# The second MLP's inner layer by seven block products per pair of token tiles, its stage unrolled and reordered

**Profiler page.** How to read it: one execution, slowest core, us unless ns; L and a number is a source line. 1 busy time by engine, 2 the same in 40 slices (tenths; PEclk the granted TensorE clock), 3 DMA queues, 4 the chain that set the end, 5 groups by cost and what they waited for, 6 DMA issues and landing times.

```text
span 843.3 us, 13042 instructions
## 1 busy us (share of the span) xinstructions
PE 813.6 (96%) x4520; PEld 691.5 (82%) x4520; DVE 536.2 (64%) x1022; ACT 401.8 (48%) x896; POOL 339.1 (40%) x370
## 2 busy tenths in 40 slices
PE   5878899999999999999999999999999999999997
PEld 4666788888888888888888799999998888888886
DVE  6999686696965766875765341434445666666664
ACT  5979676675755654656645423514202222222222
POOL 6899487767654654655445122403200000000000
PEclk8989999999999999999999999999999999999999
DMA  6622357658566455355353375334200000000000
GB/s 168 179 63 66 109 182 258 227 199 270 179 217 201 129 182 184 112 189 174 125 160 129 128 283 194 129 128 129 88 1 14 26 25 24 13 25 25 25 13 37
DMA packets 67479, 105.62 MB, mean 125 GB/s; under 512 B 29024, under 2 KB 40288, under 8 KB 67168
## 3 DMA queue, kind: packets, MB, share of 16 engines
q1 hardware_dynamic: 67120, 104.85, 38.2%
q10 hardware_dynamic: 304, 0.05, 0.0%
HBM read 83.38 MB, written 21.50 MB: 124 GB/s over the span
## 4 chain that ended last, share of the span: by engine, by line
PE 87%; DVE 7%; ACT 2%; DMA 1%; POOL 1%; SPq 1%; issue 1%; POOLq 0%; ACTq 0%
PE banks L1463 23%; PE banks L1475 22%; PE banks L1533 12%; PE banks L1605 12%; PE banks L1439 5%; PE banks L1412 5%; PE banks L1362 3%; DVE pt_lo L1099 2%; PE banks L1594 2%; PE banks L1368 1%; DVE neg_max L1081 1%; PE banks L1429 1%; DMA q_raw<-in_q_t 1%; DVE k_lo L1043 1%; SPq L552 1%
## 5 line engine op out<-in xcount | busy, mean ns | idle before, releaser
L1475 PE MATMUL banks<-g_hi,wr 128*128 128x512 f32 (+1 forms) x640 | 196.2, 375 | 0.8 <-issue 0.4
L1475 PEld LDWEIGHTS banks<-g_hi,wr 128*128 128x128 f32 x640 | 118.5, 188 | 15.8 <-POOL g_lo L730 0.8
L1463 PE MATMUL banks<-xc_hi,wr 128*128 128x512 f32 x384 | 130.7, 401 | 0.0
L712 POOL TENSOR_SCALAR prob<-prob,inv_sum,gate_all 128x576 f32<-128x576 f32 (+2 forms) x144 | 106.4, 749 | 39.7 <-DVE inv_sum L1092 39.7
L1475 PE MATMUL banks<-g_lo,wr 128*128 128x512 f32 (+1 forms) x320 | 117.6, 367 | 0.0
L730 POOL TENSOR_TENSOR g_lo<-gu,g_hi 128x512 fp32r<-128x512 f32 x48 | 63.7, 1326 | 119.3 <-ACT g_hi L857 119.1
L815 ACT ACTIVATE pt_hi<-banks 128x512 fp32r<-128x512 f32 x144 | 71.6, 519 | 51.8 <-PE banks L1412 50.1
L790 POOL TENSOR_TENSOR st<-st 128x1 f32<-128x1 f32 x18 | 9.9, 549 | 209.1 <-DVE st L1277 209.1
L1099 DVE TENSOR_TENSOR pt_lo<-banks,pt_hi 128x512 fp32r<-128x512 f32 x144 | 81.7, 586 | 8.1 <-ACT pt_hi L815 7.0
L808 ACT ACTIVATE prob<-banks,neg_max 128x576 f32<-128x576 f32 (+2 forms) x144 | 78.2, 549 | 14.7 <-DVE neg_max L1081 11.1
L1463 PEld LDWEIGHTS banks<-xc_hi,wr 128*128 128x128 f32 x384 | 72.7, 189 | 14.3
(11 more groups left out here) (130 smaller groups left out, 1768.7 us busy)
## 6 DMA issues: line engine op xcount, KB each, us to landing
wr<-split_w SPq DMA_DIRECT2D x96, 512.0 KB, 3.4
split_w<-wr SPq DMA_DIRECT2D x32, 512.0 KB, 4.2
k_raw<-in_k_t SPq DMA_DIRECT2D x16, 288.0 KB, 3.2
out<-o SPq DMA_DIRECT2D x18, 256.0 KB, 2.0
q_raw<-in_q_t SPq DMA_DIRECT2D x16, 256.0 KB, 2.8
vm_raw<-in_v_main SPq DMA_DIRECT2D x16, 256.0 KB, 3.4
wr_raw<-in_w_in SPq DMA_DIRECT2D x16, 256.0 KB, 3.9
wr_raw<-in_w_out SPq DMA_DIRECT2D x16, 256.0 KB, 3.7
```

Of the source, the lines that this page charges most:

```text
L712: pool.tensor_scalar(pr, pr, inv_sum[i % 2][:, columns(t, h)], gate, ALU.mult, ALU.mult).then_inc(prob_done, 1)
L1463: mm = pe.matmul(out_bank, w[:, a, k], x[:, k], start=(i == 0), stop=(i == 3 * KC - 1))
L1475: mm = pe.matmul(out_bank, w[:, a, k], g, start=(i == 0), stop=(i == 11))
```

**Timings so far.**

| | before |
|---|---|
| time, median of 3 runs | 844.0 us (843.87 to 844.92) |
| profiled execution, span | 843.3 us |
| second MLP after the first one's end | from 631.83 us to the end |
| TensorE busy in 640 to 820 us | 20.00 of every 20.00 us |
| VectorE busy in 640 to 820 us, per 20 us | 12.29 to 14.20 us |
| granted TensorE clock in 640 to 820 us | 1.00 |
| TensorE busy in the last 23 us | 18.89 us |

**Task.**

```python
x = attention(q, k, v, M_prev, z_prev, beta)        # causal softmax attention mixed with a memory term, (2304, 512)
h = x @ moe_w_in                                    # (2304, 2048)
x = (h * sigmoid(h)) @ moe_w_out                    # (2304, 512)

h = x @ moe2_w_in                                   # second MLP, inner layer: (2304, 512) @ (512, 1024)
e = np.exp(h - h.max(-1, keepdims=True))
solu = h * (e / (e.sum(-1, keepdims=True) + 1e-9))
mu, var = solu.mean(-1, keepdims=True), solu.var(-1, keepdims=True)
ln = (solu - mu) / np.sqrt(var + 1e-6) * g_ln
out = ln @ moe2_w_out                               # (2304, 1024) @ (1024, 512)
```

**Modification.** For two tiles at a time the inner layer is a 2 by 2 block product (rows: the two tiles; depth: halves of 256; columns: halves of 512), made with seven block products in Winograd's order and not eight. Each block product is six matmuls of 512 columns. The sums of weights are made once, during the first MLP's last stage, by VectorE; some are stored to DRAM and loaded back into memory that is free later. The sums of tokens are made per pair by GpSimd, which also makes their low parts; ScalarE makes the high parts. VectorE combines the seven products into four blocks of -h while it takes the minimum, so the separate row maximum goes, as do VectorE's two token splits. `u2` and the turned parts have two buffers. The loops are unrolled, with a new order on each engine; `EARLY` goes from 29 to 30 and the whole first pair is made there.

```diff
+PRODUCTS = [("p1", 0), ("p6", 1), ("p7", 2), ("p5", 3), ("p2", 0), ("p3", 3), ("p4", 2)]
...
+                if unit == NM * NC + NW + 9:
+                    sp.wait_ge(w2i_split, 3)
+                    sp.dma_start(split_t[:, 0:2], t12_hi_first[:].bitcast(F32)).then_inc(t_stored, 16)
+                    sp.dma_start(split_t[:, 2:5], t_lo_first[:].bitcast(F32)).then_inc(t_stored, 16)
+                if unit == NM * NC + NW + 11:
+                    sp.wait_ge(t_stored, 32)
+                    sp.dma_start(w2_out_raw[:], w2_out).then_inc(w2o_in, 16)
                 load_w(unit)
+            sp.wait_ge(h_done, HALL)
+            sp.dma_start(t12_hi[:, 1].bitcast(F32), split_t[:, 1]).then_inc(t_in[1], 16)
+            sp.dma_start(t12_lo[:, 1].bitcast(F32), split_t[:, 3]).then_inc(t_in[1], 16)
+            sp.dma_start(t3_lo[:].bitcast(F32), split_t[:, 4]).then_inc(t_in[2], 16)
+            sp.dma_start(t12_hi[:, 0].bitcast(F32), split_t[:, 0]).then_inc(t_in[0], 16)
+            sp.dma_start(t12_lo[:, 0].bitcast(F32), split_t[:, 2]).then_inc(t_in[0], 16)
...
+            def a_sums(p):
+                if p >= 2:
+                    pool.wait_ge(h2_done, product_at(p - 2, "p4"))
+                    pool.wait_ge(y_added, adds(BALL - 1))
+                elif p == 1:
+                    pool.wait_ge(yb_done, b3_index(3, 0, 1) + 1)
+                else:
+                    pool.wait_ge(x_done, len(PARTS) * NP)
+                    pool.wait_ge(y_added, adds(b_index(0, 3, KC - 1)))
+                first, second = slice(0, 2), slice(2, 4)
+                top, low, raw = 2 * p, 2 * p + 1, a_raw[p % 2]
+                s1, s2, s3, s4 = [raw[:, P_SLOT[x]] for x in ("p5", "p6", "p7", "p3")]
+                pool.tensor_tensor(s1, y_tile(low, first), y_tile(low, second), ALU.add).then_inc(a_summed, 1)
+                pool.tensor_tensor(s3, y_tile(top, first), y_tile(low, first), ALU.subtract).then_inc(a_summed, 1)
+                pool.wait_ge(a_summed, 4 * p + 1)
+                pool.tensor_tensor(s2, s1, y_tile(top, first), ALU.subtract).then_inc(a_summed, 1)
+                pool.wait_ge(a_summed, 4 * p + 3)
+                pool.tensor_tensor(s4, y_tile(top, second), s2, ALU.subtract).then_inc(a_summed, 1)
...
+            power(0)
+            for p in range(NPT):
+                if p + 2 < NPT:
+                    a_sums(p + 2)
+                power(2 * p + 1)
+                if p + 2 < NPT:
+                    for part in range(3):
+                        a_low(p + 2, part)
+                if p + 1 < NPT:
+                    power(2 * p + 2)
...
+            def keep_p1(p):
+                act.wait_ge(h2_done, product_at(p, "p1"))
+                if p:
+                    act.wait_ge(c_out, out_at(p - 1, C21_OUT))
+                act.activation(common[:], bank[0], ACT.Copy).then_inc(p1_kept, 1)
...
+            def softmax(n):
+                p, par = divmod(n, 2)
+                act.wait_ge(c_out, out_at(p, C21_OUT if par else C12_OUT))
+                if n == 1:
+                    act.wait_ge(yb_done, b3_index(3, 2, 1) + 1)
+                if n >= 2:
+                    act.wait_ge(u_done, n - 1)
+                act.activation(e2[par][:], u2[p % 2][:, par], ACT.Exp, bias=st[:, par, 2:3], scale=-1.0,
+                               accum_out=st[:, par, 3:4]).then_inc(exp2, 1)
...
+            for p in range(NPT):
+                if p:
+                    result(2 * p - 1)
+                if p + 1 < NPT:
+                    keep_p1(p + 1)
+                ln_high(2 * p)
+                if p + 2 < NPT:
+                    for part in range(3):
+                        a_high(p + 2, part)
+                if p + 1 < NPT:
+                    result(2 * p)
+                ln_high(2 * p + 1)
+                if p + 1 < NPT:
+                    softmax(2 * p + 2)
+                    softmax(2 * p + 3)
+                else:
+                    result(2 * p)
+            result(NTILE - 1)
...
+            def t_sum(n):
+                if n == 0:
+                    dve.wait_ge(w2i_in, 16)
+                    dve.wait_ge(yb_done, B3)
+                b11, b12, b21, b22 = [w2_in_raw[:, k:k + 2, f:f + 512] for k, f in ((0, 0), (0, 512), (2, 0), (2, 512))]
+                t1, t2, t3 = [t_raw[:, i] for i in range(3)]
+                if n == 2:
+                    dve.wait_ge(t_summed, 1)
+                if n == 3:
+                    dve.wait_ge(t_summed, 3)
+                to, a, b = ((t1, b12, b11), (t3, b22, b12), (t2, b22, t1), (b12, b21, t2))[n]
+                dve.tensor_tensor(to, a, b, ALU.subtract).then_inc(t_summed, 1)
...
-            def split_y(n, par):
-                src = x_t[:].rearrange("p (k n) -> p k n", k=KC)[:, :, bass.ds(n * P, P)]
-                dve.tensor_copy(y_hi[:, par], src).then_inc(y_hi_done, 1)
-                dve.wait_ge(y_hi_done, n + 1)
-                dve.tensor_tensor(y_lo[:, par], src, y_hi[:, par].bitcast(F32), ALU.subtract).then_inc(y_split, 1)
...
-                dve.tensor_reduce(st[:, par, 2:3], h2, AX.XY, ALU.max, negate=True).then_inc(max2, 1)
...
+            def share(p):
+                dve.wait_ge(h2_done, product_at(p, "p6"))
+                dve.wait_ge(p1_kept, p + 1)
+                dve.tensor_tensor(common[:], bank[1], common[:], ALU.add).then_inc(c_out, 1)
+            def share_low(p):
+                dve.wait_ge(h2_done, product_at(p, "p7"))
+                dve.wait_ge(c_out, out_at(p, U2_OUT))
+                if p >= 2:
+                    dve.wait_ge(ln_turned, 2 * (2 * p - 2))
+                dve.tensor_tensor(u2[p % 2][:, 1, 512:1024], bank[2], common[:], ALU.add).then_inc(c_out, 1)
+            def c22(p):
+                dve.wait_ge(h2_done, product_at(p, "p5"))
+                dve.wait_ge(c_out, out_at(p, W_OUT))
+                if p == 0:
+                    dve.wait_ge(powc_done, 2)
+                place = u2[p % 2][:, 1, 512:1024]
+                dve.tensor_tensor_reduce(out=place, in0=bank[3], in1=place, scale=-1.0, scalar=LARGE, op0=ALU.add, op1=ALU.min,
+                                         accum_out=st[:, 1, 13:14]).then_inc(c_out, 1)
+            def c11(p):
+                dve.wait_ge(h2_done, product_at(p, "p2"))
+                dve.tensor_tensor_reduce(out=u2[p % 2][:, 0, 0:512], in0=bank[0], in1=zero[:].to_broadcast([P, 512]), scale=-1.0,
+                                         scalar=LARGE, op0=ALU.add, op1=ALU.min, accum_out=st[:, 0, 13:14]).then_inc(c_out, 1)
+            def c12(p):
+                dve.wait_ge(h2_done, product_at(p, "p3"))
+                dve.wait_ge(c_out, out_at(p, C11_OUT))
+                dve.tensor_tensor_reduce(out=u2[p % 2][:, 0, 512:1024], in0=bank[3], in1=common[:], scale=-1.0,
+                                         scalar=st[:, 0, 13:14], op0=ALU.add, op1=ALU.min, accum_out=st[:, 0, 2:3]).then_inc(c_out, 1)
+            def c21(p):
+                dve.wait_ge(h2_done, product_at(p, "p4"))
+                dve.wait_ge(c_out, out_at(p, C22_OUT))
+                dve.tensor_tensor_reduce(out=u2[p % 2][:, 1, 0:512], in0=bank[2], in1=common[:], scale=-1.0,
+                                         scalar=st[:, 1, 13:14], op0=ALU.add, op1=ALU.min, accum_out=st[:, 1, 2:3]).then_inc(c_out, 1)
+            def middle(n):
+                par, u = n % 2, u2[n // 2 % 2][:, n % 2]
                 dve.wait_ge(exp2, n + 1)
-                dve.tensor_tensor(u2[:, par].rearrange("p (b c) -> p b c", b=2), h2,
-                                  e2[:, par].rearrange("p (b c) -> p b c", b=2), ALU.mult).then_inc(u_done, 1)
+                dve.tensor_tensor(u, u, e2[par][:], ALU.mult).then_inc(u_done, 1)
...
+            for p in range(NPT):
+                more = p + 1 < NPT
+                if p:
+                    middle(2 * p + 1)
+                spread(2 * p + 1)
+                if more:
+                    share(p + 1)
+                moments(2 * p + 1)
+                if more:
+                    share_low(p + 1)
+                ln_low(2 * p)
+                scale_ln(2 * p + 1)
+                if more:
+                    c22(p + 1)
+                    c11(p + 1)
+                    c12(p + 1)
+                ln_low(2 * p + 1)
+                if more:
+                    c21(p + 1)
+                    middle(2 * p + 2)
+                    spread(2 * p + 2)
+                    moments(2 * p + 2)
+                    scale_ln(2 * p + 2)
...
+            def small_product(p, name):
+                b = dict(PRODUCTS)[name]
+                if name == "p1":
+                    if p == 0:
+                        pe.wait_ge(gu_done, HALL)
+                        pe.wait_ge(w2i_split, 7)
+                    else:
+                        pe.wait_ge(c_out, out_at(p - 1, C11_OUT))
+                    pe.wait_ge(a_split, 3 * p + 3)
+                elif p == 0 and name in ("p5", "p6", "p7"):
```

(225 more changed lines are left out.)

133 lines of the change are left out of this document (38 added, 95 removed).

**Predicted.** The prediction took TensorE's end-to-end matmuls to bound the second MLP: 844.0 - 12.2 (fewer matmuls) + 3 (late low parts) + 2.5 (end) + 0.5 (loads) = 837.8 us, say 838 us, range 833.5 to 844.5 us.

**Effect.** The edit saved 1.1% of the run time.

The changed kernel takes 835.93 us (median of 4 runs, 834.85 to 837.33) against 844.46 us (4 runs, 843.87 to 844.97) for the kernel before. The ratio is 0.9893, with a 95% interval of 0.9880 to 0.9905: 8.5 us faster, where 838 us had been forecast in a range of 833.5 to 844.5 us.

The account below looks back on a forecast made before the run.

Parts of the forecast that it names:

- matmuls bound the stage: Second MLP: TensorE's matmuls run end to end at 0.227 us each, so a pair of tiles takes 23.5 us.
- 1.36 us per pair of tiles come off the path: Inner layer, second MLP: 42 matmuls instead of 48 save 1.36 us in each of nine pairs, 12.2 us in all.
- the first low part comes 0.4 us late in each of eight pairs: Second MLP pairs: VectorE's first low part comes 0.4 us after TensorE's covering block product ends, adding 3 us over eight pairs.
- slow case: Second MLP: 1.3 us combining passes or GpSimd slowing VectorE make a pair about 24 us, 851 us total; slower: chance 0.11.
- the end costs about 2.5 us more: Last pair: no inner layer covers its statistics, and first-tile low parts follow the second's statistics; about 2.5 us more.
- the loads of the stored weight sums cost 0.5 us: Ahead of the early pair: loading the stored weight sums adds 0.5 us.

**Why the prediction was right, and where its terms were off.**

The main cause of the measured outcome is the smaller number of matmuls on an engine that had no gap. In the second MLP TensorE's matmuls follow end to end, 0.227 us each, before and after; the change makes 42 inner ones per pair where there were 48, 54 fewer in all, 54 x 0.227 = 12.3 us. With these matmuls put back, by making one of the seven products twice, the kernel took 848.9 us against 844.9 us for the kernel before and 835.9 us for the changed one. The rest of the change thus costs time: 2.1 us in that kernel's profile, measured from a point that all kernels share, the end of unit 28 of the first MLP's last stage.

The balance from that point to the end, by the profiles of the kernel before (230.1 us) and the changed one (222.0 us): -12.3 us for the matmuls, +0.7 us for six waits of 0.11 us, +3.9 us at the end, -0.4 us for a gap of 0.41 us at 629.1 us that is gone. That is -8.1 us, the whole of the difference.

Term by term:

- That matmuls bound the stage and that 1.36 us per pair of tiles come off the path: right. A pair went from 23.58 to 22.37 us, 1.21 us less; a wait of 0.11 us makes up most of the rest.
- That the first low part comes 0.4 us late in each of eight pairs, 3 us in all, since VectorE's order is tight: the place was right, the size and the cause were not. TensorE does wait there, ahead of the outer product of a pair's first tile (5.57 us against 5.46 us), but 0.11 us in six pairs, 0.7 us in all. And the order alone would cause no wait: with GpSimd's passes cut to one column, VectorE's product over 1024 columns fell from 1.42-1.49 us to 1.22 us on average, its normalising pass from 1.05-1.18 us to 0.81 us, VectorE stood ready 0.37 us before it could start on the low part, and the outer product took 5.44 to 5.46 us. The slowing by GpSimd, which the forecast kept for its slow case, made the small wait that was measured.
- That the end costs about 2.5 us more, since the low parts of the last pair's first tile stand behind the second tile's statistics: right in kind, too small by 1.4 us. After its last transposes the kernel before lost 1.4 us (a wait of 1.07 us, and 5.74 us for 24 matmuls that elsewhere take 5.44 us). The changed one lost waits of 0.44 us and 2.92 us and 1.7 us in the twelve matmuls behind them, and with 0.2 us of small starts 5.3 us in all, 3.9 us more. What the forecast left out is TensorE's clock: after the 2.92 us of idle time the granted clock was 0.50, and twelve matmuls took 4.41 us; in three other kernels, where it was 1.00 in this place, they took 1.4 us less. These three reached their end 19.0 to 19.4 us after the start of the first tile's last transposes, the changed kernel 20.8 us. One of them had twelve useless matmuls in the wait, one had the low parts moved ahead of the statistics, and one had the wait of 2.92 us unchanged; moving the low parts alone is worth about 0.3 us.
- That the loads of the stored weight sums cost 0.5 us: no. The 42 matmuls of the first pair, which is made early and uses them first, took 9.56 us, 0.2276 us each, so nothing was waited for.
- The way to the slower side was combining passes of 1.3 us, or GpSimd slowing VectorE until VectorE sets the pair's time. The combining passes took 0.68 to 0.75 us. GpSimd did slow VectorE, by 0.2 to 0.4 us on average on the product and the normalising pass, but VectorE was busy only 111.5 of 160 us, and nearly all of the delay was hidden.

The gain itself was forecast for the right reason. That 838 us lies within 2.1 us of the 835.9 us measured is in part luck: waits in the pairs forecast 2.3 us too long and an end forecast 1.4 us too short partly cancel, and had the clock stayed up at the end, the miss would have been about 3.5 us (an estimate from the 1.4 us above, if the clock fell in the executions behind the median as it did in the profiled one). Loads forecast at 0.5 us that cost nothing and a gap of 0.4 us that went away uncounted make up most of the rest. Why the clock fell after one wait of 2.92 us and not after another stays open.

**What to carry to other kernels.**

When an engine runs end to end, taking instructions off it pays at their pace, and the question is only what the new side work costs at the few places where the order is tight; putting the removed work back as a repeat (here: one of seven products made twice) separates the two in one run. Look at the end of an unrolled pipeline on its own: there the cover is missing, an order that is free in the middle costs whole microseconds, and a wait may cost twice, once as a wait and once as matmuls at half clock. When an experiment at such an end gains time, look at the pace of the matmuls before crediting the new order: here 1.4 of 1.7 us were the clock. Work given to GpSimd is not free for VectorE even when both have time: one product took 1.75 us beside it and 1.22 us alone.

**What the runs showed of the hardware beyond what was expected.**

- Waiting cost more than the wait. TensorE idled 2.92 us; the granted clock then was 0.50 (1.2 GHz), and twelve matmuls took 4.41 us. Another kernel with the same wait kept 1.00, so the loss does not follow every such wait.
- GpSimd's passes lengthened VectorE's product of two operands in SBUF (1.22 to between 1.42 and 1.49 us) and its one-operand scaling in SBUF (0.81 to between 1.05 and 1.18 us), and left statistics (0.685 us) and passes that read PSUM (0.68 to 0.75 us) as they were. The Trainium skill, "SBUF — State Buffer", section "SBUF: two separate sides", says that VectorE and GpSimd take turns on a shared pair of ports, for operations of VectorE in a two-port mode or with two SBUF inputs. The trace agrees as to which operations suffer. GpSimd suffers too: of its token sums, all of 256 columns, those of one line took 0.74 us on average and those of another 1.72 us:

```profile
L864 POOL TENSOR_TENSOR a_raw<-a_raw,x_t 128x256 f32<-128x256 f32 x6 | 10.3, 1718 | 0.0
...
L861 POOL TENSOR_TENSOR a_raw<-x_t 128x256 f32<-128x256 f32 x6 | 4.4, 738 | 0.0
```

- The same instructions ahead of the change took 2.1 us more or less from one profiled execution to the next, and this arose near 55 us, where the granted clock was 0.50 in the profile of the kernel before and 0.68 in that of the changed one (55 to 60 us); what brought it about stays open. So a difference of this size between two single spans is no evidence for a change.
